# Window attention beside a matmul stage: two pairs of heads a block, and loads asked for two units ahead

### Which function is being tuned?

```python
def _attn_ref(q, k, v):                       # q, k, v: (4, 8, 576, 64)
    scores = scale * np.matmul(q, k.transpose(0, 1, 3, 2))
    mask = (rel >= 0) & (rel < 64)            # rel: query position - key position
    scores = np.where(mask, scores, -1000000000.0)
    scores = scores - np.max(scores, axis=-1, keepdims=True)
    attn = np.exp(scores)
    attn = attn / (np.sum(attn, axis=-1, keepdims=True) + 1e-09)
    return np.matmul(attn, v)

x = attention, heads side by side             # (2304, 512)
h = x @ moe_w_in;   x = np.maximum(0.01 * h, h) @ moe_w_out
h = x @ moe2_w_in;  out = (h * np.cos(h)) @ moe2_w_out
```

### Which lines change?

From the third chunk on, the attention goes by units of two pairs, one unit every 22 steps. The scores of both pairs are made at step 22u, their values at step 22u + 34, in visits of their own; `st_ps` holds both pairs side by side. Every pair's transposition goes by VectorE and GpSimd, with a second buffer `probsT1` for the moved blocks, which takes the place of the third weight buffer (`STAGES` 3 to 2). One copy takes the output of both pairs. The DMA queue asks for queries, keys and values of a unit two units ahead, after the scores or values that free their places, and the second layer's sums stand at other steps.

```diff
-MIX_HI = {8: (P1, P6), 14: (P2,), 19: (P7,), 24: (P5,), 26: (P4,), 31: (P3,)}
-MIX_LO = {10: (P1, P6), 16: (P2,), 21: (P7,), 26: (P5,), 28: (P4,), 33: (P3,)}
-STAGES = 3
+MIX_HI = {8: (P1,), 12: (P6,), 16: (P2,), 21: (P7,), 25: (P5,), 29: (P4,), 33: (P3,)}
+MIX_LO = {10: (P1,), 14: (P6,), 18: (P2,), 23: (P7,), 27: (P5,), 31: (P4,), 35: (P3,)}
+STAGES = 2
+UNIT = 22
+UNIT_VALUES = 34
...
 def by_blocks(c, p):
-    return c >= 2 and p < PAIRS - 1
+    return c >= 2
...
-            for c in range(2, N1):
-                for p in range(PAIRS):
-                    load_qk(pair(c, p))
-                    load_v(pair(c, p))
...
+            load_pair(0)
+            load_qk_of_two(2, 0)
+            load_qk_of_two(2, 1)
+            load_mask(2)
+            load_v_of_two(2, 0)
+            load_v_of_two(2, 1)
             for c in range(2, N1):
+                for k in range(2 * KT * FT):
+                    for u in range(PAIRS // 2):
+                        if k == UNIT * u + 2:
+                            load_qk_of_two(c, u + 2)
+                        if k == UNIT * u + UNIT_VALUES + 2:
+                            load_v_of_two(c, u + 2)
+                    if k // STEP < PAIRS:
+                        store_step(c, k)
...
             def move_blocks(c, p):
-                pool.wait_ge(pv_done, g)
+                pool.wait_ge(pv_done, g if p == 0 else g - 1)
...
-                target = probsT[:].rearrange("k (t q) -> k t q", t=4)
+                target = probsT2[p % 2][:].rearrange("k (t q) -> k t q", t=4)
...
+            def scores_of_two(c, u):
+                p = 2 * u
+                for k in (p, p + 1):
+                    pe.wait_ge(qk_in[k % QRING], 16 * (2 * c + k // QRING))
+                pe.wait_ge(scores_read, pair(c, p))
+                pe.wait_ge(o_copied, pair(c, max(p - 2, 0)) - PAIRS0)
+                if p == 0:
+                    pe.wait_ge(probsT_done, tensor_before(c, 0))
+                for k in (p, p + 1):
+                    score_tiles(k, st_ps, PAIR * (k % 2))
+
+            def values_of_two(c, u):
+                p = 2 * u
+                pe.wait_ge(scores_read, pair(c, min(p + 4, PAIRS)))
+                pe.wait_ge(o_copied, pair(c, p) - PAIRS0)
+                for k in (p, p + 1):
+                    pe.wait_ge(moved, blocks_before(c, k) + 1)
+                    pe.wait_ge(v_in[k % VRING], 16 * (2 * c + k // VRING))
+                    value_tiles(k, st_ps, PAIR * (k % 2), probsT2[k % 2])
...
             def attention(c, k):                        # TensorE
+                if c >= 2:
+                    for u in range(PAIRS // 2):
+                        if k == UNIT * u:
+                            scores_of_two(c, u)
+                        if k == UNIT * u + UNIT_VALUES:
+                            values_of_two(c, u)
+                    return
...
             def attention(c, k):                        # ScalarE
+                if c >= 2:
+                    for u in range(PAIRS // 2):
+                        if k == UNIT * u + 4:
+                            exps(c, 2 * u)
+                        if k == UNIT * u + 9:
+                            exps(c, 2 * u + 1)
...
+            def attention_of_two(c, k):                 # VectorE
+                for u in range(PAIRS // 2):
+                    p, r = 2 * u, k - UNIT * u
+                    if r == UNIT_VALUES + 1:
+                        copy_two(c, u)
+                    if r == 1:
+                        scale_mask(c, p, st_ps)
+                        row_max(c, p)
+                    if r == 6:
+                        scale_mask(c, p + 1, st_ps, PAIR)
+                        row_max(c, p + 1)
+                    if r in (9, 13):
+                        done = p + (r == 13)
+                        invert(c, done)
+                        normalise(c, done)
+                        transpose_blocks(c, done)
```

More of the change, by code:

```diff
@@ L186, in build @@
         turns = at("turns", AT_QK + 8 * KT * BIG + 12 * KH * HALF, [P, BIG])
-        stage_places = (AT_STAGE, AT_STAGE + 8 * KH * P, AT_WRAW + 12 * DM)
-        stage = [at(f"stage{k}", place, [P, 2, KH, P], F32R) for k, place in enumerate(stage_places)]
+        stage = [at(f"stage{k}", AT_STAGE + 8 * KH * P * k, [P, 2, KH, P], F32R) for k in range(STAGES)]
+        probsT2 = [probsT, at("probsT1", AT_WRAW + 12 * DM, [P, 4 * P])]
         angles = [at("angles0", AT_ACT, [P, BIG]), at("angles1", AT_GRAW, [P, BIG])]
@@ L343, in load_down @@
                 if t < WSTAGES2:
+                    sp.wait_ge(pv_done, NPAIRS)
                     sp.wait_ge(mixed_stored[(PRODUCTS * FP - 1) % STAGES], 16 * ((PRODUCTS * FP - 1) // STAGES + 1))
@@ L363, in store_mixed, with store_step, load_qk_of_two, load_v_of_two @@
                 sp.dma_start(mixed_dram[i, :, e], stage[k][:].bitcast(F32)).then_inc(mixed_stored[k], 16)
[L365 to L372, removed]
+            def store_step(c, k):
+                i, slot = mix_slot(c, k // STEP, k % STEP)
+                for e in MIX_LO.get(slot, ()):
+                    store_mixed(i, e)
+                    if e == P3 and i + 1 < FP:
+                        load_pair(i + 1)
+            def load_qk_of_two(c, u):
+                c, u = c + u // (PAIRS // 2), u % (PAIRS // 2)
+                if c < N1:
+                    load_qk(pair(c, 2 * u))
+                    load_qk(pair(c, 2 * u + 1))
+            def load_v_of_two(c, u):
+                c, u = c + u // (PAIRS // 2), u % (PAIRS // 2)
+                if c < N1:
+                    load_v(pair(c, 2 * u))
+                    load_v(pair(c, 2 * u + 1))
             def load_mixed(q):
@@ L427, in _ @@
                     load_weights(2 * EARLY + 3 * p + u)
-            for c in range(2, N1):
-                for p in range(PAIRS):
-                    load_qk(pair(c, p))
-                    load_v(pair(c, p))
[L432 to L440, removed]
+            load_pair(0)
[4 more added lines that the diff above has]
+            load_v_of_two(2, 1)
+            for c in range(2, N1):
+                for k in range(2 * KT * FT):
[6 more added lines that the diff above has]
+                        store_step(c, k)
+                    if k == 2 * STEP:
                         store_y(c - 2)
-            store_pair(N1 - 1, PAIRS - 2)
-            store_pair(N1 - 1, PAIRS - 1)
+                    if k == PAIRS * STEP and c + 1 < N1:
+                        load_mask(c + 1)
             load_x2(0)
@@ L530, in _ @@
             for c in range(2, N1):
-                for p in range(PAIRS - 1):
+                for p in range(PAIRS):
                     move_blocks(c, p)
@@ L546, in _, with score_tiles @@
         def _(pe):
-            def score_tiles(g, st):
+            def score_tiles(g, st, c0=0):
                 u = qk_sb[:, g % QRING, :]
@@ L553, in score_tiles @@
                             q0 = P * i + TILE * a
-                            mm = pe.matmul(st[TILE * a:TILE * a + TILE, h, P * i:P * i + P], u[rows, q0:q0 + TILE],
+                            mm = pe.matmul(st[TILE * a:TILE * a + TILE, h, c0 + P * i:c0 + P * i + P], u[rows, q0:q0 + TILE],
                                            u[rows, QC + q0:QC + q0 + P], start=True, stop=True)
@@ L561, in transpose_tiles, with value_tiles @@
                 mm.then_inc(transposed, 1)
-            def value_tiles(g, st):
+            def value_tiles(g, st, c0=PAIR, blocks=probsT):
                 v = v_sb[:, g % VRING, :]
@@ L569, in value_tiles @@
                             k0 = P * (2 * h + i) + TILE * a
-                            o0 = PAIR + P * i + TILE * a
+                            o0 = c0 + P * i + TILE * a
                             mm = pe.matmul(st[D * h:D * h + D, 0, o0:o0 + TILE], v[:, v0:v0 + D],
-                                           probsT[:, k0:k0 + TILE], start=True, stop=True)
+                                           blocks[:, k0:k0 + TILE], start=True, stop=True)
                 mm.then_inc(pv_done, 1)
+            def scores_of_two(c, u):
[16 more added lines that the diff above has]
+                    value_tiles(k, st_ps, PAIR * (k % 2), probsT2[k % 2])
             def scores(c, p):
@@ L826, in attention @@
                     copy_transposed(c, p - 1, st_ps)
-                if r == 4 and p < PAIRS:
+                if c < 2 and r == 4 and p < PAIRS:
                     exps(c, p)
+                if c >= 2:
[4 more added lines that the diff above has]
+                            exps(c, 2 * u + 1)
                 i, slot = mix_slot(c, p, r)
@@ L832, in attention @@
                         mixed_hi(i, e)
-                if k == PAIRS * STEP + 4:
+                if c < 2 and k == PAIRS * STEP + 4:
                     copy_transposed(c, PAIRS - 1, st_ps)
@@ L1064, in transpose_blocks, with scale_mask @@
                 dve.transpose(probs[:, (p + 2) % PRING, :], probs[:, p % PRING, :]).then_inc(blocks_done, 1)
```

(24 more changed lines are left out.)

### What does the profiler show before the change?

The page is one execution under the profiler, slowest core; times in us unless marked ns, Lnnn a source line. Parts: engine busy times, 40 slices in busy tenths (PEclk is TensorE's granted clock), DMA queues, the critical chain, the costliest instruction groups (busy, mean ns, idle before and its releaser), DMA issues.

```text
span 854.7 us, 13225 instructions
## 1 busy us (share of the span) xinstructions
PE 838.0 (98%) x5020; PEld 717.1 (84%) x5020; DVE 438.9 (51%) x706; ACT 412.5 (48%) x864; POOL 252.1 (29%) x425
## 2 busy tenths in 40 slices
PE   8899999999999999999999999999999999999998
PEld 5889877887787877788888889898889898899896
DVE  5575555526563466623111565556665556655554
ACT  5676443435433444423343654555644555644533
POOL 4674255404652056604344130006030006000000
PEclk9999999999999999999999999999999999999999
DMA  8753254304433064113312462432552422623401
GB/s 297 246 187 106 77 172 158 126 1 161 167 127 127 13 215 151 75 56 142 136 50 104 167 234 87 138 122 86 207 200 87 172 88 87 240 92 102 158 1 74
DMA packets 40382, 111.80 MB, mean 131 GB/s; under 512 B 3840, under 2 KB 6784, under 8 KB 37248
## 3 DMA queue, kind: packets, MB, share of 16 engines
q1 hardware_dynamic: 40320, 110.97, 37.2%
HBM read 86.84 MB, written 24.12 MB: 130 GB/s over the span
## 4 chain that ended last, share of the span: by engine, by line
PE 90%; DVE 4%; ACT 3%; issue 2%; DMA 0%; POOL 0%; ACTq 0%; DVEq 0%; SPq 0%
PE h_ps L636 23%; PE y_ps L653 22%; PE h_ps L700 19%; PE y_ps L721 14%; PE st_ps L721 7%; PE st_ps L571 2%; PE st_ps L554 2%; ACT probs L813 1%; DVE h L1218 1%; PE st_ps L560 1%; DVE probs L1075 1%; ACT angles L951 0%; ACT g L967 0%; DVE angles L1212 0%; ACT angles L939 0%
## 5 line engine op out<-in xcount | busy, mean ns | idle before, releaser
L653 PE MATMUL y_ps<-g_both,w_down 128*128 128x512 f32 (+1 forms) x960 | 212.8, 372 | 0.2 <-DVE g_both L1155 0.2
L653 PEld LDWEIGHTS y_ps<-g_both,w_down 128*128 128x128 f32 x960 | 168.3, 190 | 32.8 <-issue 2.8
L700 PE MATMUL h_ps<-xc,mixed 128*128 128x384 f32 x1008 | 181.4, 336 | 5.3 <-ACT h L921 4.1
L636 PE MATMUL h_ps<-x_hi,w_up 128*128 128x512 f32 (+1 forms) x640 | 185.4, 374 | 0.0
L700 PEld LDWEIGHTS h_ps<-xc,mixed 128*128 128x128 f32 x1008 | 176.3, 188 | 9.0 <-issue 4.4
L495 POOL COPY probsT<-probs 32x128 f32<-32x128 f32 x336 | 118.4, 352 | 166.9 <-DVE probs L1064 92.1
L721 PE MATMUL y_ps<-w_down,g 128*128 128x512 f32 x576 | 139.3, 390 | 0.0
L1155 DVE TENSOR_TENSOR g_both<-g_raw,g_both 128x512 fp32r<-128x512 f32 (+1 forms) x80 | 58.4, 730 | 148.5 <-ACT g_both L853 148.5
L636 PEld LDWEIGHTS h_ps<-x_hi,w_up 128*128 128x128 f32 x640 | 114.5, 189 | 22.0 <-issue 2.8
L721 PEld LDWEIGHTS y_ps<-w_down,g 128*128 128x128 f32 x576 | 107.8, 188 | 21.6
L636 PE MATMUL h_ps<-x_lo,w_up 128*128 128x512 f32 (+1 forms) x320 | 118.2, 369 | 0.0
(11 more groups left out here) (90 smaller groups left out, 749.0 us busy)
## 6 DMA issues: line engine op xcount, KB each, us to landing
mixed<-mixed_w SPq DMA_DIRECT2D x24, 1792.0 KB, 7.3
mixed_w<-stage SPq DMA_DIRECT2D x56, 256.0 KB, 2.1
qk_sb<-qk SPq DMA_DIRECT2D x36, 288.0 KB, 3.7
v_sb<-values SPq DMA_DIRECT2D x36, 256.0 KB, 4.0
w_raw<-w_in SPq DMA_DIRECT2D x32, 256.0 KB, 3.1
w_raw<-w_out SPq DMA_DIRECT2D x32, 256.0 KB, 3.3
x<-layer_out SPq DMA_DIRECT2D x3, 1536.0 KB, 11.5
layer_out<-y_out SPq DMA_DIRECT2D x4, 1024.0 KB, 5.0
```

The source lines that it names most:

```text
L636: mm = pe.matmul(h_ps[:, j % 2, 0:width], w_up[:, j, w, cols], x[:, kt, 0:width], start=kt == 0 and a == 0, stop=kt == KT - 1 and a == 2)
L653: mm = pe.matmul(y_ps[m // 2][:, m % 2, 0:width], w_down[:, j, w, cols], g_both[:, r, g, 0:width], start=j == 0 and a == 0, stop=j == FT - ...
L700: mm = pe.matmul(h_ps[:, e % 2, 0:HALF], mixed[q % 2][:, e, w, kt], xc[:, e, x, kt], start=e in OPENS and kt == 0 and a == 0, stop=kt == K ...
```

### What were the times without the change?

| | us |
|---|---|
| median of three runs (857.79 to 857.86) | 857.85 |
| the profiled execution's own time | 856.49 |
| its span | 854.7 |
| TensorE busy (98% of the span) | 838.0 |
| VectorE busy (51%) | 438.9 |
| ScalarE busy (48%) | 412.5 |
| GpSimd busy (29%) | 252.1 |
| share of TensorE in the chain that ended last | 90% |

### Did it help?

Faster: a run takes 0.91% less time than it did.

| | before | after |
|---|---|---|
| median of four runs each, us | 857.82 (857.72 to 857.86) | 849.88 (848.57 to 850.06) |
| the profiled execution's own time, us | 856.49 | 848.57 |
| its span, us | 854.7 | 846.6 |
| its mean granted TensorE clock | 0.998 | 1.000 |

The kernel became faster: the ratio of after to before is 0.9909, with a 95% interval from 0.9893 to 0.9924. The difference of the medians is 7.9 us. Not all of it is the change's: executions come with and without a short stretch near the start in which TensorE runs at 1.2 GHz, half of its full 2.4 GHz, and at an equal mean clock the difference is 6.5 us, as is shown further down.

The account below looks back on a forecast made before the run. TensorE's own stream was the bound: two visits fewer 0.46 us, transposes 0.44, groups around them 0.05, so 0.95 us a chunk, 2.9 us for three; 857.85 - 2.9 = 855.0 us, range 853.6 to 856.4.

Parts of the forecast that it names:

- Where the time is decided: In the changed chunks TensorE's own stream bounds the kernel; the change counts by what it does there; twelve wide matmuls 2.72 us.
- The price of the blocks: On TensorE, a score block of sixteen records takes 0.60 us, a value block 0.61 us; their number stays, so no gain.
- Two visits fewer and no transposes: TensorE, per chunk: ten block visits become eight, saving 0.46 us; last pair's four transposes save 0.44 us, groups around them 0.05.
- No new wait: GpSimd's two moves, 13.3 us, end near 23 us into a unit, before the values near 27 us; TensorE needn't wait.
- the queue's earlier loads: DMA queue's loads for the attention units, asked for earlier, only add slack; no saving counted.

### Why was the prediction too small?

**Where the time is decided: right.** The prediction said that TensorE's own stream bounds the changed chunks and that only what leaves that stream counts. TensorE is at work without a gap in these chunks before and after, and the change's whole gain is in its stream: three chunks of 99.6 us became three of 97.4 to 97.5 us.

**The price of the blocks: the step that failed.** The prediction took 0.60 us for sixteen records of scores and 0.61 us for sixteen of values, and said that "the blocks themselves stay as many", so that they gave nothing. The main cause of the outcome is that two equal blocks side by side cost less than twice one: of the 0.60 us some 0.17 us is the price of going over to matmuls of another tile size (scores have tiles of 64 by 64, values of 128 by 64, wide matmuls of 128 by 128), and a second block of the same kind right behind the first doesn't pay it. A double block of scores takes 1.03 us and one of values 1.08 us; a chunk's sixteen blocks fell from about 9.7 us to 4 x 1.03 + 4 x 1.08 = 8.4 us, 1.3 us a chunk or 3.9 us in all. Three runs show that it is the tile size. With one 128 by 128 matmul of 64 columns put between the two score blocks, with no visit more, a visit went from 1.03 to 1.56 us and the kernel at an equal clock from 849.9 to 856.4 us. With a matmul of 64 by 64 and 128 columns in that place the visit took only 1.25 us, and the starts of its records show that the extra 0.22 us is that matmul's own time. With the double blocks cut in two by three wide matmuls the kernel took 859.0 us. Nor is it the number format: values and then scores, both float32, cost their full 0.61 and 0.60 us side by side. The kernel before could hide this, since its equal blocks never stood next to each other, and each paid the price. But its trace had a sign of it: after the four float32 transposes, which have the tile size of the wide float32r matmuls, twelve of these took 2.75 us, and after scores or values 2.94 to 2.96 us.

The Trainium skill, in "TensorEngine Tiling (Array Packing)", section "Key Properties", says that a change of tiling mode, and not merely of tile, drains the engine. By that rule a visit of two equal blocks has two such changes, one of values and then scores three, and one with a 128 by 128 matmul between two score blocks four, and the traces agree in the order: 1.03 to 1.08, 1.21 and 1.56 us, of which some 0.11 us is that matmul's own. Going over to the small tiles costs 0.14 to 0.17 us by the traces, and the twelve wide matmuls behind a visit take 0.22 to 0.27 us longer. That the price is a drain no run here shows.

**Two visits fewer and no transposes: right.** The prediction put them at 0.46 us and 0.49 us a chunk. What the visits add to the wide matmuls behind them fell from about 2.34 us to 1.96 us a chunk, by 0.38 us. With the transposes alone taken over by VectorE and GpSimd the chunk took 99.08 in place of 99.58 us, 0.50 us less. Together they are 0.88 us a chunk, 2.6 us in all, against the 2.9 us of the prediction; with the 3.9 us above that is 6.5 us, where the three chunks lost 6.4 us.

**No new wait: right.** The prediction counted on GpSimd's moves being done before the values need them. Two pairs' moves were put at 13.3 us and took 12.53 us, and ended 4.3 us before they were needed; from 80 to 420 us TensorE waited for nothing, before and after. (The prediction counted one wait at a value block; the trace has two more, of 0.6 and 0.2 us, also ahead of the changed chunks.) That the queue's earlier loads add only slack was right too: with the loads asked for one unit ahead instead of two, the chunk stayed at 97.47 us.

**What wasn't forecast at all: the clock.** The measured difference of 7.9 us has about 1.5 us in it that isn't the change's. In the first chunk, ahead of everything that the change touches, an execution may have a stretch of some 3 us at 1.2 GHz, and of the two profiled executions that of the kernel before had it (granted clock 0.51 and 0.61 from 33 to 37 us) and that of the kernel after not. More executions of the kernel before fell into groups at 855.0, 856.5 and 858.1 us, with mean clocks of 1.000, 0.998 and 0.995. At 1.000 the change gives 855.0 to 848.6 us, at 0.998 856.5 to 849.9 us. The times that were compared first had more of it before than after, and the 857.85 us from which the prediction subtracted was such a slow time; for these runs of before this is inferred from their times. It is not what made the prediction too small: at an equal clock the change is still worth 6.5 us where 2.9 us was forecast.

### What carries over to other kernels?

Where small matmuls are slipped in between large ones, count the changes of tile size and not the matmuls: put equal ones side by side, and let no matmul of another size stand between them. A block's duration beside a different neighbour is no price for a block beside its like, so look for a place in the trace where equal work stands together before multiplying. And before a difference of a fifth of a per cent is explained, compare the executions' granted clocks.

### What was not expected of the hardware?

One 128 by 128 matmul of 64 columns between two blocks of 64 by 64 tiles cost 0.53 us a visit, of which its own share can be put at 0.11 us (an estimate: four transposes of the same tile size took 0.44 us in the trace before); the rest, some 0.42 us, is the two changes of tile size.

The stretch at 1.2 GHz comes and goes between executions of one program: 855.0, 856.5 and 858.1 us of the kernel before at mean clocks of 1.000, 0.998 and 0.995, although TensorE's wait of 2.84 us for VectorE ahead of it is the same in the profiled executions of before and after. The Trainium skill, in "TensorE: Matmul & The Clock Gate", section "What's actually happening", says that the clock follows the engine's recent activity as seen in a window that runs by itself and doesn't start with the kernel. That would let the same wait cost an execution the clock or not, and the groups agree with it; where the window stood in these executions no run here shows.
